# Seven block products in place of eight for the up projections of an attention, MoE and MLP kernel, with operand sums streamed from DRAM

## What was changed

The up products of a pair of tiles (768 tokens by 512 inner by 512 hidden) are seen as a 2 by 2 product of blocks: tokens by tile, the inner dimension in two halves of 256, the hidden columns in two halves of 256. The eight block products become seven, in the form with shared sums (Winograd's), for which sums of weight blocks and of x blocks are made ahead. A block product is made in two halves of 128 hidden columns, each of 6 matmuls of 384 columns; three pairs of them continue in the bank of an earlier product after ScalarE has copied that one out. VectorE then adds two partial sums for each chunk. The seven x operands of each pair of tiles (sums, split in high and low) are made once per layer by GpSimd, stored in DRAM, and read into a ring of seven SBUF slots for every pair and every unit; weights have one buffer instead of two. The gate logits are made from unsplit float32, and the Sinkhorn steps are spread over four pairs. One matmul is 384 columns as before, and the down rows have the same matmuls in another order.

```diff
...
+PAIR = 2 * TOK
+PAIR_TILES = N // PAIR
+PAIR_ROWS = PAIR // PART
+HALF_F = UF // 2
+PRODUCTS, PER_TILE = 7, 14
...
+P1, P2, P6, P3, P5, P7, P4 = range(PRODUCTS)
+SEQUENCE = [(i, f) for f in range(2) for i in (P1, P2, P6, P3, P5)] + [(i, f) for i in (P7, P4) for f in range(2)]
+PRODUCT_BANK = {P1: 0, P6: 0, P5: 0, P2: 1, P3: 2, P7: 3, P4: 3}
+CONTINUES = (P6, P5, P4)
...
+KEPT = [(0, (0, 0), made(P1, 0)), (0, (1, 0), made(P6, 0)), (2, (0, 2), made(P3, 0)),
+        (4, (0, 1), made(P1, 1)), (4, (1, 1), made(P6, 1)), (6, (0, 3), made(P3, 1)),
+        (3, (1, 2), made(P7, 0)), (7, (1, 3), made(P7, 1))]
+CHUNKS = [(1, 1, (0, 0), made(P2, 0), 1), (0, 2, (0, 2), made(P5, 0), 3),
+          (5, 5, (0, 1), made(P2, 1), 4), (4, 6, (0, 3), made(P5, 1), 6),
+          (0, 0, (1, 2), made(P7, 0), 7), (4, 4, (1, 3), made(P7, 1), 8),
+          (3, 3, (1, 0), made(P4, 0), 2), (7, 7, (1, 1), made(P4, 1), 5)]
+NH = len(CHUNKS)
+Y_BANK = (1, 2, 5, 6, 3, 7)
...
-        w1_hi, w1h_at, _ = place("w1_hi", [PART, 2, KC, UF], F32R)
-        w1_lo, w1l_at, _ = place("w1_lo", [PART, 2, KC, UF], F32R)
-        w2_hi, w2h_at, _ = place("w2_hi", [PART, 2, FC, UF], F32R)
-        w2_lo, w2l_at, _ = place("w2_lo", [PART, 2, FC, UF], F32R)
+        ring, ring_at, ring_size = place("ring", [PART, PRODUCTS, 2, 2, TOK], F32R)
+        w1 = place("w1", [PART, PRODUCTS, 2, 2, HALF_F], F32R)[0]
+        w2 = place("w2", [PART, 2, FC, UF], F32R)[0]
+        raw = place("raw", [PART, KC, UF], F32)[0]
+        w_sum = place("w_sum", [PART, 3, 2, HALF_F], F32)[0]
...
+            def store_operand(n, q):
+                g = PRODUCTS * n + q
+                sp.wait_ge(op_ok, g + 1)
+                sp.dma_start(scratch[n // PAIR_TILES][n % PAIR_TILES, BUILD[q], :, :],
+                             staged[:, g % 2, :, :, :].rearrange("p s c n -> p (s c n)").bitcast(F32)).then_inc(op_out[g % 2], 16)
+            def load_slot(p, t, i, mlp=0, built=None):
+                if not isinstance(p, int) or p:
+                    sp.wait_ge(up, PER_TILE * (p - 1) + LAST_USE[i])
+                if built is not None:
+                    sp.wait_ge(*operand(built, BUILD.index(i)))
+                sp.dma_start(ring[:, i, :, :, :].rearrange("p s c n -> p (s c n)").bitcast(F32),
+                             scratch[mlp][t, i, :, :]).then_inc(ring_in[i], 16)
...
+            with sp.Fori(1, MOE_UNITS - 1) as u:
+                load_operands(u * PAIR_TILES + 1, 1)
+                load_w1(u + 1)
+                load_operands(u * PAIR_TILES + 2, 2)
+                load_operands(u * PAIR_TILES + 3, 0)
+                load_w2(u + 1)
...
+            def w1_slot(v, i):
+                if i == P4:
+                    pool.wait_ge(w_diff, 4 * (v + 1))
+                src = {P1: raw[:, 0:2, 0:HALF_F], P2: raw[:, 2:4, 0:HALF_F], P6: w_sum[:, 1, :, :],
+                       P3: raw[:, 2:4, HALF_F:UF], P5: raw[:, 0:2, HALF_F:UF], P7: w_sum[:, 0, :, :],
+                       P4: w_sum[:, 2, :, :]}[i]
+                if not isinstance(v, int) or v:
+                    used = pool.to_reg(PER_TILE * (PAIR_TILES * v - 1) + LAST_USE[i])
+                    pool.wait_ge(const_step, 1)
+                    pool.wait_ge(up, used)
+                nc.gpsimd.tensor_copy(w1[:, i, 0, :, :], src).then_inc(w1_hi, 1)
+                pool.wait_ge(w1_hi, PRODUCTS * v + i + 1)
+                nc.gpsimd.tensor_tensor(w1[:, i, 1, :, :], src, w1[:, i, 0, :, :].bitcast(F32),
+                                        ALU.subtract).then_inc(w1_ok, 1)
...
+            def make_operand(n, q):
+                x = xT[n % PAIR_TILES] if n < PAIR_TILES else x2[n % 2 ^ 1]
...
+                if i in (P5, P6, P3, P7):
+                    pool.wait_ge(op_ok, g)
+                    one, two, op = {P5: (a21, a22, ALU.add), P6: (x_sum[:, :, :], a11, ALU.subtract),
+                                    P3: (a12, x_sum[:, :, :], ALU.subtract), P7: (a11, a21, ALU.subtract)}[i]
+                    nc.gpsimd.tensor_tensor(x_sum[:, :, :], one, two, op).then_inc(op_sum, 1)
+                    pool.wait_ge(op_sum, 4 * n + q - 1)
+                    src = x_sum[:, :, :]
+                else:
+                    src = {P1: a11, P2: a12, P4: a22}[i]
+                if g >= 2:
+                    pool.wait_ge(op_out[g % 2], 16 * (g // 2))
+                nc.gpsimd.tensor_copy(staged[:, g % 2, 0, :, :], src).then_inc(op_hi, 1)
+                pool.wait_ge(op_hi, g + 1)
+                nc.gpsimd.tensor_tensor(staged[:, g % 2, 1, :, :], src, staged[:, g % 2, 0, :, :].bitcast(F32),
+                                        ALU.subtract).then_inc(op_ok, 1)
...
+            def product(u, p, n):
+                i, f = SEQUENCE[n]
+                if f == 0:
+                    pe.wait_ge(w1_ok, PRODUCTS * u + i + 1)
+                    pe.wait_ge(ring_in[i], 16 * (p + 1))
+                if i in CONTINUES:
+                    pe.wait_ge(kept, len(KEPT) * p + {P6: 1 + 3 * f, P5: 2 + 3 * f, P4: 7 + f}[i])
+                if n == 0:
+                    pe.wait_ge(y_ok, PAIR_ROWS * p + 1)
+                if 4 * f + PRODUCT_BANK[i] in Y_BANK and i not in CONTINUES:
+                    pe.wait_ge(y_ok, PAIR_ROWS * p + Y_BANK.index(4 * f + PRODUCT_BANK[i]) + 1)
                 fs = slice(f * PART, (f + 1) * PART)
+                for c in range(2):
+                    for s, (w, x) in enumerate(((0, 0), (0, 1), (1, 0))):
+                        last = nc.tensor.matmul(bank[4 * f + PRODUCT_BANK[i]][:, 0:TOK], w1[:, i, w, c, fs],
+                                                ring[:, i, x, c, :], start=(c == 0 and s == 0 and i not in CONTINUES),
+                                                stop=(c == 1 and s == 2), skip_group_check=i in CONTINUES)
+                last.then_inc(up, 1)
...
+                pe.wait_ge(w2_ok, FC * (u + 1))
+                for j, order in enumerate(((0, 2, 1, 3), (2, 3, 0, 1))):
+                    for fs in (order[:-1], order[-1:]):
+                        for n in range(SUB):
+                            ns = slice(n * PART, (n + 1) * PART)
+                            if j == 1 and n == SUB - 1:
+                                pe.wait_ge(h_ok, NH * p + NH)
+                            for f in fs:
+                                if n == 0:
+                                    pe.wait_ge(h_ok, NH * p + FC * j + order.index(f) + 1)
+                                for s, (h, w) in enumerate(((h_hi, 0), (h_hi, 1), (h_lo, 0))):
+                                    last = nc.tensor.matmul(bank[Y_BANK[SUB * j + n]][:, :], h[:, j, f, ns],
+                                                            w2[:, w, f, :], start=(f == order[0] and s == 0),
+                                                            stop=(f == order[-1] and s == 2))
...
+                pe.wait_ge(wg_in, 16)
+                for r in range(ROWS):
+                    t, n = divmod(r, PAIR_ROWS)
+                    if n == 0:
+                        pe.wait_ge(x_out, 2 * PAIRS * min(t + 2, B))
                     for c in range(KC):
+                        last = nc.tensor.matmul(bank[3][:, r * E:(r + 1) * E], xT[t][:, c, n * PART:(n + 1) * PART], wg_raw[:, c, :],
+                                                start=(c == 0), stop=(c == KC - 1))
...
+            for p in range(2, 2 * PAIR_TILES):
+                for n in range(PER_TILE):
+                    product(p // PAIR_TILES, p, n)
+                    if n == 7:
+                        pe.wait_ge(added, NH * p + 2)
+                        column_sums(2 * (p - 2))
+                def second_sums():
+                    pe.wait_ge(h_ok, NH * p + 5)
+                    column_sums(2 * (p - 2) + 1)
+                down_rows(p // PAIR_TILES, p, after_first=second_sums)
...
+            def keep(p, n, scale=1.0):
+                src, (j, f), product = KEPT[n]
+                act.wait_ge(up, PER_TILE * p + product)
+                nc.scalar.activation(h_turn[:, j, f, :], bank[src][:, 0:TOK], ACT.Copy, scale=scale).then_inc(kept, 1)
...
+                relu(p, 0)
+                keep(p, 2)
+                relu(p, 1)
+                if turned is not None:
+                    x2_row(turned + 2, bank[3])
+                keep(p, 3)
+                keep(p, 4)
+                relu(p, 2)
+                keep(p, 5)
+                keep(p, 6)
+                relu(p, 3)
+                keep(p, 7)
+                for k in range(4, NH):
+                    relu(p, k)
...
+            def add(p, k, mlp=False):
+                src, to, (j, f), product, saved = CHUNKS[k]
+                dve.wait_ge(up, PER_TILE * p + product)
+                dve.wait_ge(kept, len(KEPT) * p + saved)
+                if mlp:
+                    nc.vector.scalar_tensor_tensor(out=bank[to][:, 0:TOK], in0=bank[src][:, 0:TOK], scalar=TURNS,
```

(251 more changed lines are left out.)

569 lines of the change are left out of this document (282 added, 287 removed).

## The computation

```python
# attention: 4 x 8 heads, 576 positions, width 64, causal window 128 with linear bias; attn_out -> x (2304 x 512)
scores = np.where(mask, scale * q @ k.T + bias, -1e9)
x = softmax(scores) @ v
# routing and experts: E = 8, F = 1024
logits = x @ w_gate
P = np.exp(logits - logits.max())
for _ in range(8):
    P /= P.sum(1, keepdims=True) + 1e-09
    P /= P.sum(0, keepdims=True) + 1e-09
    P *= N / E
for e in range(E):
    h = np.maximum(x @ w1[e], 0.0)
    out += P[:, e:e + 1] * (h @ w2[e])
# then a dense layer, d_ff = 2048
h = out @ w_in
g = h * np.cos(h)
return g @ w_out
```

## The kernel as it stood

| | |
|---|---|
| median of 3 runs | 2206.4 us (2206.1 to 2212.25) |
| the profiled execution | 2206.07 us, span 2204.3 us |
| PE busy | 2170.4 us (98%), 11658 matmuls |
| DVE busy | 813.7 us (37%) |
| ACT busy | 492.9 us (22%) |
| POOL busy | 372.3 us (17%) |
| DMA | 61.50 MB, mean 28 GB/s |
| chain of waits, by engine | PE 95%; DVE 1%; POOL 1%; DMA 1%; SPq 1% |

### One profiled run, no edit

One profiled execution on the slowest core, in us unless ns is written; L12 is line 12 of the kernel. 1 busy time (PEld: TensorE's weight loads), 2 busy tenths in 40 slices (PEclk: granted clock), 3 DMA queues, 4 the chain that ended last, 5 costly groups with the idle time before them and its releaser, 6 DMA issues.

```text
span 2204.3 us, 31827 instructions
## 1 busy us (share of the span) xinstructions
PE 2170.4 (98%) x11658; PEld 1969.6 (89%) x11658; DVE 813.7 (37%) x1691; ACT 492.9 (22%) x1064; POOL 372.3 (17%) x416
## 2 busy tenths in 40 slices
PE   7899999999999999999999999999999999999999
PEld 6788899899899899899899899999999888898998
DVE  4553432332222222222222222222222355655655
ACT  4553011011011011011011011011011143543543
POOL 5441220202012020202112020202112020202000
PEclk8999999999999999999999999999999999999999
DMA  3321110101010010101010010101010000100001
GB/s 99 113 72 35 39 39 0 38 0 38 0 38 19 19 38 0 38 0 38 0 38 19 19 38 0 38 0 38 0 38 19 20 22 17 39 0 19 0 29 57
DMA packets 32609, 61.50 MB, mean 28 GB/s; under 512 B 21040, under 2 KB 21040, under 8 KB 27440
## 3 DMA queue, kind: packets, MB, share of 16 engines
q1 hardware_dynamic: 32560, 60.84, 8.3%
HBM read 56.12 MB, written 4.72 MB: 28 GB/s over the span
## 4 chain that ended last, share of the span: by engine, by line
PE 95%; DVE 1%; POOL 1%; DMA 1%; SPq 1%; issue 0%; ACT 0%; POOLq 0%; DVEq 0%
PE bank L475 44%; PE bank L488 30%; PE mix_bank L488 15%; PE mix_bank L424 3%; PE bank L405 1%; PE bank L385 1%; DVE h_lo L935 1%; DMA raw<-in_wB 0%; PE mix_bank L497 0%; ACT h_hi L684 0%; DVE h_gate L949 0%; POOL q_lo L331 0%; POOL k_lo L319 0%; PE bank L437 0%; DMA k_raw<-in_kT 0%
## 5 line engine op out<-in xcount | busy, mean ns | idle before, releaser
L475 PE MATMUL bank<-xT_hi,w_hi 128*128 (+1 forms) x1920 | 643.9, 335 | 3.2 <-DVE h_lo L935 3.2
L475 PE MATMUL bank<-xT_hi,w_lo 128*128 (+1 forms) x1920 | 642.2, 334 | 0.0
L475 PE MATMUL bank<-xT_lo,w_hi 128*128 (+1 forms) x1920 | 641.9, 334 | 0.0
L634 ACT ACTIVATE h_hi<-bank 128x384 fp32r<-128x384 f32 x384 | 188.9, 492 | 1360.7 <-PE bank L475 1360.7
L870 DVE SCALAR_TENSOR_TENSOR h_lo<-bank,h_hi 128x384 fp32r<-128x384 f32 x384 | 214.0, 557 | 577.3 <-ACT h_hi L634 577.3
L488 PE MATMUL bank<-w_hi,h_lo 128*128 128x512 f32 x960 | 374.8, 390 | 0.0
L488 PE MATMUL bank<-w_lo,h_hi 128*128 128x512 f32 x960 | 374.6, 390 | 0.0
L488 PE MATMUL bank<-w_hi,h_hi 128*128 128x512 f32 x960 | 374.4, 390 | 0.0
L475 PEld LDWEIGHTS bank<-xT_hi,w_hi 128*128 128x128 f32 x1920 | 360.5, 188 | 7.5 <-DVE h_lo L935 3.3
L475 PEld LDWEIGHTS bank<-xT_lo,w_hi 128*128 128x128 f32 x1920 | 360.5, 188 | 2.1
L475 PEld LDWEIGHTS bank<-xT_hi,w_lo 128*128 128x128 f32 x1920 | 360.4, 188 | 0.0
(11 more groups left out here) (101 smaller groups left out, 1454.7 us busy)
## 6 DMA issues: line engine op xcount, KB each, us to landing
raw<-in_wA SPq DMA_DIRECT2D x20, 1024.0 KB, 4.7
raw<-in_wB SPq DMA_DIRECT2D x20, 1024.0 KB, 4.7
k_raw<-in_kT SPq DMA_DIRECT2D x16, 288.0 KB, 3.2
q_raw<-in_qT SPq DMA_DIRECT2D x16, 288.0 KB, 3.6
out<-y SPq DMA_DIRECT2D x18, 256.0 KB, 2.0
vv<-in_v SPq DMA_DIRECT2D x32, 128.0 KB, 2.4
vv<-in_v SPq DMA_DIRECT2D x32, 16.0 KB, 2.6
wg_raw<-in_wg SPq DMA_DIRECT2D x1, 16.0 KB, 2.2
```

Source lines behind the costliest of these rows:

```text
L475: last = nc.tensor.matmul(h_bank(f)[:, 0:TOK], w[:, buf, c, fs], x[:, c, cols], start=(c == 0 and s == 0), stop=(c == KC - 1 and s == 2))
L634: nc.scalar.activation(h_hi[:, j, f, :], h_bank(f)[:, 0:TOK], ACT.Relu).then_inc(h_hi_ok, 1)
```

## Expected

The prediction took TensorE's issue rate to bound the kernel where the change acts. Its terms summed as 2206 - 125 + 6 + 8 + 5 = 2100 us, range 2078 to 2138.

## On the chip

The edit saved 4.9% of the run time.

The changed kernel takes 2101.62 us (median of 4 runs, 2091.18 to 2104.21) against 2206.25 us before: the ratio is 0.9506, with a 95% interval of 0.9481 to 0.9531. The profiled execution took 2104.21 us with a span of 2102.4 us, 101.9 us less than the span before.

What follows compares the result with a forecast made beforehand.

Steps and rivals of the forecast that it cites:

- The count of matmuls: Up products: 12 of 96 matmuls fewer per pair of tiles, 720 over 60 pairs at 0.173 us, 124.6 us off.
- Streaming stays hidden: Operand loads: 5.5 MB a pair takes 26 of 31 us, slots free some 23 us before next use, so loads stay hidden.
- The feared way to slower: Slot loads sustain too little; TensorE waits about 4 us in each of 60 pairs, 2340 us; slower by over 0.3%: 0.07.
- Copies and adds in the experts: Experts: eight copies and eight adds a pair; needed copies end about 0.3 us ahead of their products, no stall expected.
- The dense layer: ScalarE and VectorE, about 20 and 22 us a pair; last chunk just ahead of down rows; 6 us back for 12 pairs.
- Sinkhorn: Steps delay VectorE's adds and, through ScalarE's order, the copies: 2 us in each of four pairs, 8 us.
- Gate logits: Float32 gate logits, operand building and the turn to the dense layer: together 5 us added.

## Looking back

### Why the prediction was right, and which of its steps missed

**The main cause.** The kernel is faster because TensorE issues 84 up matmuls for a pair of tiles instead of 96, at 0.173 us each, and nothing that was put in their place reaches its path in a steady pair. A pair fell from 33.03 to 30.95 us, 2.083 us in each of 60 pairs, 125.0 us in all. With the twelve matmuls put back as a repeated product, and all else of the change kept, the pair was 33.02 us again and the kernel took 2218.86 us (one run, with the kernel before at 2213.39 us beside it), against 2101.62 us with seven products and 2206.25 us before.

**The count of matmuls.** The prediction took 720 matmuls at 0.173 us, 124.6 us; the trace has 125.0. This term carried the forecast of 2100 us (measured 2101.62, ratio to before 0.9506, 0.9481 to 0.9531).

**Streaming stays hidden.** The prediction expected the operand loads to cost TensorE nothing. Right, with more room than was given: it had put the loads of a pair at 26 of 31 us, from the 4.7 us that one load of 1024 KB takes to land (by the row's own units, seven loads of 768 KB at that rate are 24.7 us). In the experts' pair that begins at 600.42 us the seven loads and a weight load, 6.5 MB, came in between about 607 and 625 us, as windows of the changed kernel show (us, length, granted clock, DMA share, GB/s):

```profile
614.00:616.00 2.00, 1.00 1.03 430
616.00:618.00 2.00, 1.00 1.00 418
...
622.00:624.00 2.00, 1.00 1.02 427
624.00:626.00 2.00, 1.00 0.42 172
626.00:628.00 2.00, 1.00 0.00 0
```

The queue then rested until the next slots came free, after 637 us. Issue to landing is 8.2 us in the median although the queue moves the bytes at this rate: the seven loads are issued within 8.64 us and queue behind one another. With the loads cut to 8 KB the pair kept its 30.95 us and the kernel took 2103.83 us. The Trainium skill, page "HBM Reference", section "Specifications (TRN2)", puts a core that streams alone at about 425 GB/s, bounded by its 16 DMA engines; the windows from 614 to 624 us, at 418 to 430 GB/s with a DMA share of 1.0, agree. The feared way to slower, 4 us of waiting in each pair, was far off: the queue was idle in some 13 of 31 us.

**Copies and adds in the experts.** The prediction laid eight copies and eight adds beside the products and expected no stall. Right: no wait of TensorE lies between 415 and 1650 us. VectorE's work in that part rose from 252 to 380 us in 920 and ScalarE's from 109 to 221, all beside the matmuls.

**The dense layer: a missed step.** The prediction gave back 6 us there, for a chain of ScalarE and VectorE whose last chunk would end just ahead of the down rows. It does (24.3 to 25.6 us into a pair, asked for at 26.9), and the trace shows no stall in the steady dense pairs. The layer behind its third pair lost 3.2 us less than before, as the old kernel's waits for the low half of h are gone; the 2.1 us that TensorE idles in the second and third pair are counted with the turn to the layer. What hides the chain is the order in which the down rows ask for chunks: the fourth chunk is ready 17.3 to 18.0 us into a pair, about 3 us after the up products end, but is asked for only after 27 down matmuls, at 20.7 us. With the waits moved ahead of each tile's rows the kernel took 2153.91 us: 3.3 us of waiting in each of 12 pairs in the mean, and slower down rows behind half of the waits.

**Sinkhorn: a step of the right kind, sized too high.** 8 us were forecast, 5.4 us are lost (four pairs of 32.0 to 33.0 us), 3.2 us more than before. The path is the one foreseen: VectorE's row steps delay an add, that delays a ReLU on ScalarE, and the copy behind it in ScalarE's order keeps a continued product waiting (2.2 us in 4 waits, the longest 1.3).

**Gate logits: the step that failed.** The prediction gave them, with operand building and the turn to the dense layer, 5 us; the first pair alone lost 19.8 us. The logits went from 48 split matmuls of 384 columns (8.3 us, and 1.2 us of small transposes) to 72 float32 matmuls of 8 columns, each of which is two instructions in the trace: 144 in 28.06 us. The first 30, mostly at the upper clock level (2.4 GHz), took 3.7 us, 0.123 each, by which 144 would be about 17.7 us, an estimate; the others ran at the lower level (1.2 GHz, granted clock 0.50), 0.21 each, and so did most of the 18 up matmuls behind, 5.69 us instead of 3.1. By this estimate some 8 us of the loss are the passes themselves, beyond what the old logits took, and some 13 us the clock. With a quarter of the logits the first pair fell from 63.8 to 40.4 us and the kernel to 2069.8 us. With all of them spread among the up products the clock was low from about 184 to 231 us and the first pair took 71.3 us (kernel 2111.33 us).

**Why the total was still met.** The additions were forecast as 19 us (6, 8 and 5) and came to 23 (-3.2, 3.2 and 2.0 + 19.8 + 1.1): two terms too high by 14 us together and one too low by 18. That these misses nearly cancel is luck: the term of 125 us is what the prediction had right, and the closeness of its total is not.

**What stays open.** Whether the clock falls because the matmuls have 8 columns or because they are unsplit float32 was not told apart. Nor was it found what sets the start of the first pair, which lay at 178 to 192 us in executions with the same or nearly the same code before it, with different stretches of low granted clock in the attention. The 2.0 us counted above for a later start is within this spread; the spread may also be part of the 13 us between the fastest and the slowest run of the changed kernel, which the one profiled execution cannot show.

### What to carry to other kernels

Where TensorE's issue time is the path, a block product saved is worth its matmuls times the start-to-start interval, here to within half a microsecond in 125, if each extra copy, add and load has a place in the schedule: lay them against the products one by one, and let the consumer ask for chunks in the order in which they come. Price the loads at the rate of a full queue, not by the landing time of a single one. And price small matmuls that are moved to another form by their number of instructions and by the clock that they leave behind them, not by their columns.

### What the runs showed of the hardware that was not expected

- A stretch in which TensorE was busy all the time (4.00 of 4.00 us) with float32 matmuls of 8 columns ran at a granted clock of 0.50, and the clock did not rise when products of 384 columns made up 1.16 of each 2.67 us. After the block it took about 5 us of dense products to come back. The Trainium skill, page "TensorE: Matmul & The Clock Gate", section "What's actually happening", says that the clock is throttled by default and that activity releases it; the clock did come back under dense products here, but an engine that the profile counts as busy all the time did not keep it.
- A short wait of TensorE can lower the clock too, but need not. With the waits of the down rows moved ahead of each tile, seven dense pairs had a wait of 2.9 us: behind two of them the 36 down matmuls took 9.76 and 9.77 us (granted clock 0.86 and 0.85), behind the other five 8.43 or 8.44 us (granted clock 1.00), against 8.20 us without a wait. Behind the five waits of 3.25 to 5.28 us they took 8.40 us once and 10.04 to 11.04 us four times.
- A float32 matmul with a 128-column stationary operand and 8 moving columns stands in the trace as two weight loads and two matmuls, 0.123 us for each pair of them mostly at full clock and 0.21 us at half clock (0.19 in groups of eight between products). The Trainium skill, page "FP8 and Floating Point Precision", section "TensorE Precision Notes", speaks of four passes for true float32; this trace has two instructions for each such matmul, and what goes on inside one it does not show.
- DMA at up to 430 GB/s beside TensorE changed neither the interval of matmuls (30.95 us a pair with and without the bytes of the slot loads) nor the time of the copies on ScalarE (492 ns in the median with them, 493 without).
